# Constant transpositions in four gaps of TensorE, between the router and the experts

## The diff under test

The single run of 28 constant transpositions becomes four places: 10 ahead of the totals, 26 ahead of the index products, 38 behind them, and 5 behind each of the first three gathered tiles (15). Nothing waits for any of them but TensorE itself, which runs in order; they all write the same corner of one bank of PSUM.

```diff
-    BUSY = 28
+    BUSY = (10, 26, 38, 5)
...
                 pe.wait_ge(f_oh, 1)
                 counts(0, LAST, f_cnt)
+
+            def constant_products(count):
+                for i in range(count):
+                    nc.tensor.transpose(psum[:, 5, 0:P], ident[:], ident[:])
+            constant_products(BUSY[0])
             pe.wait_ge(s_oh, 3)
             nc.tensor.matmul(psum[:, 4, 0:NE + 1], ones[:, 0:P], cum_part[:], start=True, stop=True
                              ).then_inc(s_tot, 1)
...
+            constant_products(BUSY[1])
             pe.wait_ge(s_hi, 1)
             for t in range(NT):
                 pe.wait_ge(s_lo, t + 1)
                 last = nc.tensor.matmul(psum[:, 1, ID_AT:ID_AT + NT], lo_onehot[:, t], hi_id[:, :, t], start=t == 0, stop=t == NT - 1)
             last.then_inc(s_ids, 1)
-            for i in range(BUSY):
-                nc.tensor.transpose(psum[:, 5, 0:P], ident[:], ident[:])
+            constant_products(BUSY[2])
...
                         last = transpose_rows(0, k, i)
                         if i == TG:
                             last.then_inc(s_xTp, 1)
+                    if i < TG:
+                        constant_products(BUSY[3])
```

## The program it belongs to

```python
def reference(...):
    attn_out = _attn_ref(**attn_kwargs)                 # 4 x 8 heads, 768 steps, head size 48
    x = attn_out.transpose(0, 2, 1, 3).reshape(B * S, H * D)   # 3072 tokens x 384
    x = _moe_ref(x=x, **moe_kwargs)                     # route, then one of 8 experts, 384 -> 1024 -> 384
    return _moe2_ref(x=x, **moe2_kwargs)                # dense gated layer, 384 -> 1536 -> 384

def _moe_ref(x, modality_id, w_gate, modality_bias, w1, w2):
    logits = x @ w_gate + modality_bias[modality_id]
    e_idx = np.argmax(logits, axis=1)
    ...
    for e in range(E):
        mask = e_idx == e
        h = np.maximum(x[mask] @ w1[e], 0.0)
        out[mask] = gate_w[mask, None] * (h @ w2[e])
```

## The kernel as it stood

| what | value |
|---|---|
| time, median of 3 runs | 965.97 us (964.29 to 966.72) |
| the profiled execution | 963.56 us, its span 961.8 us |
| PE busy | 918.6 us, 96% of the span |
| DVE, ACT, POOL busy | 58%, 39%, 19% |
| share of PE in the chain that ended last | 89% |
| mean granted TensorE clock | 0.985 |
| last product of the first stage ends | 249.67 us |
| the 28 constant transpositions | 261.19 to 265.85 us |
| idle time of PE from 270.7 to 284 us | none |

### Profiler output for the unedited kernel

The page is one execution under the profiler, slowest core; times in us unless marked ns, Lnnn a source line. Parts: engine busy times, 40 slices in busy tenths (PEclk is TensorE's granted clock), DMA queues, the critical chain, the costliest instruction groups (busy, mean ns, idle before and its releaser), DMA issues.

```text
span 961.8 us, 15380 instructions
## 1 busy us (share of the span) xinstructions
PE 918.6 (96%) x6014; PEld 877.4 (91%) x6014; DVE 558.4 (58%) x960; ACT 372.3 (39%) x537; POOL 178.8 (19%) x207
## 2 busy tenths in 40 slices
PE   2899999999799999999999999999999999999996
PEld 1678988889689999999989999999999999999995
DVE  7998967865736666666544445444444544445442
ACT  8999889765534544444521111111111111111111
POOL 7144363255542210100000010101001010000101
PEclk9899999999799999999999999999999999999999
DMA  7454323401579777766410000101000010000000
GB/s 254 125 134 109 93 82 102 119 9 71 197 253 332 251 223 253 229 195 191 132 53 1 25 25 1 50 1 42 9 26 25 1 50 1 26 25 1 25 1 25
DMA packets 68662, 90.56 MB, mean 94 GB/s; under 512 B 26576, under 2 KB 55520, under 8 KB 68581
## 3 DMA queue, kind: packets, MB, share of 16 engines
q1 hardware_dynamic: 57444, 62.91, 21.9%
q0 software_dynamic: 4288, 14.18, 4.1%
q10 hardware_dynamic: 6848, 12.39, 3.9%
HBM read 69.72 MB, written 19.72 MB: 93 GB/s over the span
## 4 chain that ended last, share of the span: by engine, by line
PE 89%; DVE 4%; ACT 2%; issue 2%; DMA 1%; POOL 0%; POOLq 0%; DVEq 0%; ACTq 0%
PE psum L2404 31%; PE psum L2416 16%; PE psum L2355 11%; PE psum L2368 11%; PE psum L1968 4%; PE psum L1959 4%; PE psum L2004 2%; PE psum L1985 2%; PE psum L1947 2%; PE psum L2007 2%; PE psum L1927 2%; PE psum L1938 1%; PE psum L2325 1%; DVE arena L975 0%; DMA yT_scratch<-group_work 0%
## 5 line engine op out<-in xcount | busy, mean ns | idle before, releaser
L2404 PE MATMUL psum<-xT_parts,w_parts 128*128 128x384 f32 x1728 | 318.5, 337 | 1.6 <-issue 1.6
L2404 PEld LDWEIGHTS psum<-xT_parts,w_parts 128*128 128x128 f32 x1728 | 303.9, 188 | 1.9 <-issue 1.9
L1471 DVE TENSOR_TENSOR group_work<-group_work,psum 128x384 f32<-128x384 f32 x96 | 53.2, 554 | 235.2 <-ACT group_work L1908 235.2
L1908 ACT ACTIVATE group_work<-psum 128x384 f32<-128x384 f32 x96 | 47.1, 491 | 364.4 <-PE psum L2404 359.7
L2416 PE MATMUL psum<-w_parts,act_parts 128*128 128x384 f32 x864 | 168.0, 338 | 1.7 <-DVE act_parts L1478 1.6
L2416 PEld LDWEIGHTS psum<-w_parts,act_parts 128*128 128x128 f32 x864 | 152.3, 188 | 4.4 <-DVE act_parts L1478 4.4
L652 POOL DMA_INDIRECT out<-group_work,sorted_id x24 | 23.4, 977 | 535.7 <-ACT group_work L1915 530.8
L2355 PE MATMUL psum<-xT_parts,expert_parts 128*128 128x400 f32 x576 | 118.7, 351 | 0.3 <-ACT xT_parts L1894 0.3
L2368 PE MATMUL psum<-act_parts,expert_parts 128*128 128x400 f32 x576 | 114.8, 343 | 0.0
L2355 PEld LDWEIGHTS psum<-xT_parts,expert_parts 128*128 128x128 f32 x576 | 105.2, 191 | 0.7 <-issue 0.4
L2368 PEld LDWEIGHTS psum<-act_parts,expert_parts 128*128 128x128 f32 x576 | 104.8, 188 | 0.2
(11 more groups left out here) (201 smaller groups left out, 1029.5 us busy)
## 6 DMA issues: line engine op xcount, KB each, us to landing
group_work<-in_w_pieces SPq DMA_DIRECT2D x64, 384.0 KB, 4.0
yT_scratch<-group_work ACTq DMA_DIRECT2D x8, 600.0 KB, 5.9
arena<-in_q_rows SPq DMA_DIRECT2D x24, 192.0 KB, 3.6
arena<-in_k_rows SPq DMA_DIRECT2D x24, 192.0 KB, 4.1
arena<-in_v_rows SPq DMA_DIRECT2D x24, 192.0 KB, 3.2
x_scratch<-x_all SPq DMA_DIRECT2D x24, 192.0 KB, 1.9
group_work<-yT_scratch SPq DMA_DIRECT2D x8, 576.0 KB, 3.9
xs_scratch<-group_work POOLq DMA_DIRECT2D x7, 576.0 KB, 5.3
```

What stands on the lines that cost most here:

```text
L1471: link(nc.vector.tensor_tensor(sig[:, w % 2, :], sig[:, w % 2, :], psum[:, w % 2, 0:GW], ALU.mult))
L2404: last = nc.tensor.matmul(psum[:, b, 0:GW], wt[:, i, k, f * P:(f + 1) * P], x_p[:, j, g % 2, k, 0:GW], start=(k == n == 0), stop=(k == KC ...
```

## Expected

The prediction took TensorE to bound the kernel from 270 us on, with VectorE's routing, index list, gathers and transposed tiles ahead. Terms: -0.1 (first fall) - 1.4 (second fall) + 0.3 (added transpositions) = -1.2 us, or 964.8 us, range 963.0 to 966.8.

## Measured

Run time stayed within half a per cent, up by 0.48%.

The changed kernel takes 969.91 us (median of 5 runs, 968.51 to 972.12) against 965.45 us for the kernel before (5 runs): ratio 1.0048, 95% interval 1.0037 to 1.0059. It is 4.5 us slower, where 1.2 us faster was forecast. Its profiled execution took 968.51 us, the shortest of the five, with a span of 966.7 us.

A forecast was written before the change was run, and what follows sets the result against it.

The forecast's parts named there:

- From 270 us on, TensorE bounds the kernel without a gap: From the expert products to the end: TensorE never waits, so moving the first expert products moves the end by as much.
- The second fall of the clock: At 271.4 us, after short waits between gathered tiles: half clock slows the first 18 expert products; removing it gains 1.4 us.
- 38 are 4.2 us and end before the first tile lands: Behind the index products: 38 transpositions at full clock take 4.2 us, ending before the first gathered tile lands at 265.85.
- the first fall: At 253.9 us, after a 3.07 us wait for the totals: clock falls to 0.50; avoiding it gains 0.1 us.
- The other side that was named: At the 24 index products: the 26 transpositions delay them by up to 1.5 us, second fall stays; end 967.5 us.

## Review

### Why the prediction was wrong

**The main cause.** TensorE came to the experts' sixth step before that step's weights. In the changed kernel it waited 2.04 us for them, and behind the wait the clock was at half level for most of 18 products, 1.45 us more. From the first second-layer product to the dense stage the profile of the changed kernel took 223.4 us, against 219.6 and 219.7 in two profiles of the kernel before: 3.7 to 3.8 us, of which these two are 3.5. When the load of these weights was put ahead of the wait for the first group's stored rows, with nothing of the change taken away, the kernel took 965.36 us (ratio to before 0.9998, interval 0.9989 to 1.0007) against 969.91 us.

**"From 270 us on, TensorE bounds the kernel without a gap, so whatever moves the first expert products moves the end by as much": wrong, and the step that failed.** That TensorE didn't wait was true of the order of times in that one profile, and not of the slack. The sixth step's split weights were ready at 286.88 us and used at 287.12; in a second profile of the kernel before they were ready at 290.02 and used at 290.07. Any gain over these 0.05 to 0.24 us had to become a wait there, since the weights are requested only when the first group's rows have been gathered and stored, a chain of GpSimd and DMA that TensorE doesn't shorten.

A wait that swallows a gain doesn't yet make the kernel slower. Two things did, and the prediction had no term for either. First, the weights came later: counted from the totals' product, they were ready at 35.95 us in the changed kernel, against 34.14 and 35.29 in the two profiles of before, so the sixth step began 0.7 to 1.6 us later, although TensorE was free for it at 33.97 us and not at 34.4 or 35.2. Second, the clock fell behind the wait, 1.45 us. At this step waits of 1.0, 1.2 and 1.4 us in other runs left the clock at full; behind those of 2.0 to 3.2 us it fell.

**The second fall of the clock, worth 1.4 us: right.** The first 18 expert products took 3.77 us where they had taken 5.31. They began 0.0 to 0.9 us later behind the totals' product, so from there to the first second-layer product the changed kernel took 21.8 us, the kernel before 22.5 and 23.3: 0.7 to 1.5 us gained, about as forecast. (The fall it removes was at 270.9 us by stretches of 0.2 us, not at 271.4; the sum doesn't use this.) With the weights loaded earlier and the second group's rows transposed one step later, the whole change ended 1.5 us below before in one batch (ratio 0.9987, interval 0.9978 to 0.9996) and 0.6 us below in another (0.9993, up to 1.0004). But before with 61 transpositions that are never run and the same two moves was as fast (0.9988). So this gain isn't shown to come from the constant products.

**"38 are 4.2 us and end before the first tile lands": wrong in size.** They took 6.01 us, because the clock fell 0.9 us into them; the first tile's transposition followed at 269.0 us without a wait. The change doesn't take the first fall away, it puts it later. With only these 38 the kernel was 1.6 us slower (interval 0.2 to 3.0 thousandths). The Trainium skill, "TensorE: Matmul & The Clock Gate", section "Part 4: PE-mode transpose", states that transposes don't count as activity for the clock as other products do. The traces bear this out in part: the clock fell during constant transpositions here (at 264.0 us, 0.9 us into the 38) and, with 10 and 26 ahead and 28 behind, during the 26; but it also rose among them, at 264 us in the kernel before and near 267.3 us in the changed one, where TensorE had run nothing else for 4 us.

**The other side that was named, 967.5 us by late index products: didn't happen.** The 26 ran at full clock in 3.03 us and the index products weren't late. The direction was right, the mechanism was another, and 967.5 us is still 2.4 us short of what was measured.

**What the change does by being there and not by what it runs.** The kernel before with 61 transpositions in a branch that isn't taken, as many as the change adds, took 967.60 us (ratio 1.0021), and its profile had the same wait of 2.0 us with the same half clock. The changed kernel, run once more, had 1.0030. Much of the loss, then, needs no constant product to be run. Both come back with the two moves. The traces show two reasons why the longer program meets the wait. With 61 unrun transpositions the first expert products had kept the full clock (18 in 3.78 us); why the clock stayed there is open. And a packet of 16 KB of kind "instruction" came among the stores of the first group's rows, which then ended later: from the second store's issue to the request for the second group's rows, which goes ahead of the sixth step's weights, it took 6.8 to 7.0 us in five profiles with such a packet (the changed kernel's two among them) and 5.4 to 5.6 us in five without. That is 1.2 to 1.5 us, read from the traces and not isolated by a run.

**What stays open besides.** Of the 4.5 us first measured, the wait with its half clock less the gain explains 2.2 to 3.2 (245.2 from the totals' product to the dense stage, against 243.0 and 242.1), and a second measurement of the same kernel gave 2.9. The rest of the first measurement, 1.3 to 2.3 us, isn't placed. The 2.0 us by which the profile of after is behind at the totals' product (254.7 against 252.7) aren't shown to be it: a second profile of the kernel before had 254.7 as well, and the changed kernel's second had 253.3.

### What to carry to other kernels

An engine that shows no idle time isn't proof that a microsecond saved ahead of it reaches the end: look up when each of its next inputs was ready and subtract that from when it was used; the smallest difference (0.24 us in one profile here, 0.05 in another) is all that can be gained before the feeding chain has to move too. Then ask whether the change moves that chain itself: here the weights came 0.7 to 1.8 us later, and that is a loss which no gain ahead of it repays. Price a new wait at its length and, where the traces show one, the half clock behind it (2.04 + 1.45 us). When a change adds instructions, run as many in a branch that is never taken as a control: here that alone moved the time by 2.1 and by 5.5 thousandths. Where it does, look in the DMA queues for packets of kind "instruction" near the transfers and stops in question.

### What the runs showed of the hardware that wasn't expected

The length of TensorE's program moves the time by up to 5.2 us, with the same work run. With 51 unrun transpositions the kernel took 970.72 us against 965.53 with none, with 61 it took 967.60 against 966.14. One part of it is a stop of 1.4 to 1.9 us after exactly seven products of the dense stage, marked as waiting for nothing; two kernels that add 51 instructions (all unrun in one, all run in the other) had it, and it went when ten unrun ones were added to the second, which fell from 967.78 to 964.54 us. Both had half clock behind it and a dense stage of 469 to 470 us, not 467. The Trainium skill, "Runtime: NRT & Kernel Launch", section "Instruction fetch mechanics", states that instructions are fetched ahead in order and in blocks, and that a taken branch to code that isn't there yet stalls the engine until it has been fetched. The dense stage lies behind the branches over the groups that aren't needed, and the traces agree as far as they go: in both kernels a packet of 16 KB of kind "instruction" was under way when TensorE stopped, and TensorE went on 1.30 and 1.36 us after it was through. Which instructions it held isn't recorded.

The other part is that such a packet can hold up ordinary transfers. When one came among the stores of the first group's rows, their last large packets (4.6 KB) went out one by one, and the stores ended 1.1 to 1.4 us later than in the profiles without (last packet at 5.6 to 5.7 us behind the second store's issue, against 4.3 to 4.5).

The clock's falls aren't fixed to the work. With the same instructions run, the first expert products had half clock in both profiles of the kernel before (18 products in 5.31 us in one), and with 61 unrun transpositions full clock in both profiles, with and without the two moves (3.78 us in one).
